# Attention, a gated mixing layer and routed experts on one core: weights turned one step later, mixing from row differences

**Profile.** How to read it: one execution, slowest core, us unless ns; L and a number is a source line. 1 busy time by engine, 2 the same in 40 slices (tenths; PEclk the granted TensorE clock), 3 DMA queues, 4 the chain that set the end, 5 groups by cost and what they waited for, 6 DMA issues and landing times.

```text
span 1230.5 us, 23943 instructions
## 1 busy us (share of the span) xinstructions
PE 1114.4 (91%) x9010; PEld 860.6 (70%) x9011; DVE 764.0 (62%) x1624; ACT 590.1 (48%) x1057; POOL 417.8 (34%) x494
## 2 busy tenths in 40 slices
PE   5999999889898989989999999984799999999996
PEld 4888888778888878888888898973444444444442
DVE  6999999998898998999999978003301010100100
ACT  3576675766665776776777576320011111111111
POOL 0334544444444444444545344320111111111111
PEclk8899999999999999999999899986799999999998
DMA  6810011100100110000000000007532623421010
GB/s 139 244 29 17 16 27 37 34 11 20 34 20 13 41 34 21 14 2 7 9 14 2 14 2 8 7 14 286 180 122 77 250 80 139 157 78 34 33 34 4
DMA packets 81745, 70.96 MB, mean 58 GB/s; under 512 B 61991, under 2 KB 61991, under 8 KB 81642
## 3 DMA queue, kind: packets, MB, share of 16 engines
q1 hardware_dynamic: 77586, 58.26, 15.3%
q0 software_dynamic: 4000, 11.28, 2.7%
q10 hardware_dynamic: 56, 0.02, 0.0%
HBM read 60.08 MB, written 11.27 MB: 58 GB/s over the span
## 4 chain that ended last, share of the span: by engine, by line
PE 77%; ACT 12%; issue 5%; SPq 2%; POOL 1%; DMA 1%; DVE 1%; ACTq 0%; POOLq 0%; DVEq 0%
PE PM L1093 16%; PE SIX L1212 13%; PE PM L1228 10%; PE PM L1090 10%; PE SIX L1045 8%; PE SIX L1016 6%; ACT BIG L657 4%; PE SIX L1031 4%; ACT BIG L645 3%; PE SIX L1228 2%; PE SIX L1120 2%; PE SIX L1222 2%; ACT BIG L651 1%; ACT MT L677 1%; ACT MT L678 1%
## 5 line engine op out<-in xcount | busy, mean ns | idle before, releaser
L833 DVE MAX8 TOP<-BIG 128x8 f32<-128x576 f32 x576 | 405.7, 745 | 27.7 <-ACT BIG L651 27.6
L842 DVE MATCH_REPLACE8 BIG<-TOP,BIG 128x576 f32<-128x576 f32 x432 | 316.9, 740 | 0.0
L518 POOL TENSOR_TENSOR BIG<-BIG 128x576 f32<-128x576 f32 x144 | 200.1, 1410 | 132.2 <-ACT BIG L640 132.2
L1093 PE MATMUL PM<-XM,WMIX 128*128 128x128 f32 (+3 forms) x1632 | 226.5, 294 | 2.8 <-ACT XT L696 1.7
L1093 PEld LDWEIGHTS PM<-XM,WMIX 128*128 128x128 f32 x1632 | 209.4, 198 | 8.5 <-ACT XT L696 1.9
L964 DVE TENSOR_SCALAR WMIX<-SIX 128x512 f32<-128x512 f32 x22 | 15.2, 691 | 270.5 <-PE SIX L1212 270.5
L1212 PE MATMUL SIX<-BIG,WMIX 128*128 x352 | 160.4, 599 | 5.5 <-ACT WMIX L770 4.6
L1090 PE MATMUL PM<-KSQ,WMIX 128*128 128x128 f32 (+3 forms) x1088 | 145.4, 288 | 0.0
L1090 PEld LDWEIGHTS PM<-KSQ,WMIX 128*128 128x128 f32 x1088 | 134.4, 191 | 3.5
L1228 PE MATMUL PM<-BIG,WMIX 128*128 x288 | 129.6, 593 | 0.0
L651 ACT ACTIVATE BIG<-SIX 128x1152 f32<-128x1152 f32 x72 | 81.4, 1130 | 87.7 <-PE SIX L1016 76.3
(11 more groups left out here) (128 smaller groups left out, 1091.2 us busy)
## 6 DMA issues: line engine op xcount, KB each, us to landing
BIG<-in_moe_w SPq DMA_DIRECT2D x16, 2048.0 KB, 13.2
x_rows<-XROW SPq DMA_DIRECT2D x24, 192.0 KB, 2.1
BIG<-in_k SPq DMA_DIRECT2D x32, 128.0 KB, 2.4
BIG<-in_q SPq DMA_DIRECT2D x32, 128.0 KB, 2.6
BIG<-in_v SPq DMA_DIRECT2D x32, 128.0 KB, 2.4
WMIX<-in_moe_w_k SPq DMA_DIRECT2D x1, 2048.0 KB, 8.9
WMIX<-in_moe_w_v SPq DMA_DIRECT2D x1, 2048.0 KB, 16.1
WMIX<-in_moe_w_r SPq DMA_DIRECT2D x1, 1024.0 KB, 11.1
```

The lines of the kernel that those rows point to most:

```text
L518: nc.gpsimd.tensor_tensor(P[:, t, :], SC[n % 3][:, t, :], P[:, t, :], ALU.subtract).then_inc(sub_done, 1)
L833: nc.vector.max(TOP[:, n % 2, t, 8 * r:8 * r + 8], src[:, t, :]).then_inc(top, 1)
L842: nc.vector.match_replace(WK[:, t, :], TOP[:, n % 2, t, 8 * r:8 * r + 8], src[:, t, :], NEG).then_inc(top, 1)
L1093: last = nc.tensor.matmul(o, (wk if kind == "k" else wr)[:, c, f * 128:(f + 1) * 128], XM[:, at % 2, "kr".index(kind), c, 0:n], start=(c = ...
```

**Timings so far.**

| | before |
|---|---|
| median of 3 runs | 1235.16 us (1235.08 to 1248.55) |
| the profiled execution, its time and its span | 1232.29 us, 1230.5 us |
| mean granted TensorE clock | 0.963 |
| PE busy | 1114.4 us (91%) |
| DVE busy | 764.0 us (62%) |
| ACT busy | 590.1 us (48%) |
| POOL busy | 417.8 us (34%) |
| chain that ended last | PE 77%, ACT 12%, issue 5% |

**Computes.**

```python
scores = scale * q @ k.T                       # 4 batches, 8 heads, 576 x 576, head size 64
mask = scores >= kth                           # kth: the 32nd largest of each row
attn = softmax(where(mask, scores, -1e9))
x = attn @ v                                   # as 4 x 576 x 512

x_prev = x shifted down by one row, first row zero
xk = mu_k * x + (1.0 - mu_k) * x_prev
xr = mu_r * x + (1.0 - mu_r) * x_prev
x1 = sigmoid(xr @ w_r) * (maximum(xk @ w_k, 0) ** 2 @ w_v)      # w_k 512 x 1024, w_v 1024 x 512

logits = x1 @ w_gate                           # 8 experts; a local gate decides whether a row
e = argmax(logits) or the row before's expert  # takes a fresh expert or the previous row's
out = softmax(logits)[e] * (maximum(x1 @ w1[e], 0) @ w2[e])
```

**Patch.** P becomes two buffers, used in turn, and turning, the product with V and the output's eviction are done for step k-2 in slot k instead of for step k-1. The places A, B and C become A and B with new budgets; jobs X become ready one slot later, and job results are evicted at other points of ScalarE's order. The mixing computes x - x_prev once on GpSimd; ScalarE multiplies it by mu_k and by mu_r, and GpSimd adds x_prev to each. A unit of mixing is now both mixed rows of one 128-column chunk, two units a slot (four mixed rows), where it was one mixed row, three a slot. The dummy matmuls write to a job's PSUM bank instead of PTR and PS. Some small tiles move into the space of others, and 1 - mu (`om`) is no longer computed.

```diff
-ROOM = {"A": 2.9, "B": 1.4, "C": 1.5}
-BUSY = {"A": 2.2, "B": 0.9, "C": 0.9}
-ENDS = {"A": 2, "B": 1, "C": 2}
+ROOM = {"A": 2.9, "B": 2.9}
+BUSY = {"A": 2.3, "B": 2.0}
+ENDS = {"A": 3, "B": 3}
...
-        todo.append(("X", q, 0, chunk_end(q) + 2))
+        todo.append(("X", q, 0, chunk_end(q) + 3))
...
+        PF = [sb(f"P{i}", [128, 2 * S]) for i in range(2)]
+        P = [t.rearrange("p (t s) -> p t s", t=2) for t in PF]
...
+            def difference(i, c):
+
+                u = MIX_PLACE[i, c]
+                _, t0, n, q = BLOCKS[i]
+                wait(pool, job_out, PLACE_OF["X", q, 0] + 1)
+                nc.gpsimd.tensor_tensor(DX[:, u % 2, 0:n], XT[:, c, 1 + t0:1 + t0 + n], XT[:, c, t0:t0 + n], ALU.subtract).then_inc(dx_done, 1)
+
+            def add_mix(i, c):
+
+                u = MIX_PLACE[i, c]
+                _, t0, n, _ = BLOCKS[i]
+                for w in range(2):
+                    wait(pool, mt_done, 2 * u + w + 1)
+                    if i > 1:
+                        wait(pool, job_done, last_job("kr"[w], i - 2) + 1)
+                    nc.gpsimd.tensor_tensor(XM[:, i % 2, w, c, 0:n], MT[:, u % 2, w, 0:n], XT[:, c, t0:t0 + n], ALU.add).then_inc(mix_done, 1)
...
                 products(k, "C")
+                products(k, "A1")
+                if k - 3 in SEEN:
+                    normalize(k - 3)
                 products(k, "A2")
+                products(k, "A3")
+                for n, u in enumerate(MIX_AT.get(k, [])):
+                    if n < 2:
+                        difference(*u)
+                for n, u in enumerate(MIX_AT.get(k, [])):
+                    add_mix(*u)
+                    if n + 2 < len(MIX_AT[k]):
+                        difference(*MIX_AT[k][n + 2])
                 if k - 2 in SEEN:
-                    normalize(k - 2)
...
+                    denominators(k - 2)
                 products(k, "B")
...
                     wait(act, topk_done, n + 1)
-                    wait(act, tr_done, n)
-                    nc.scalar.activation(P[:, t, :], SC[n % 3][:, t, :], ACT.Relu, bias=NB[:, n % 2, t, 1:2], scale=-HUGE).then_inc(relu_done, 1)
+                    wait(act, tr_done, n - 1)
+                    nc.scalar.activation(P[n % 2][:, t, :], SC[n % 3][:, t, :], ACT.Relu, bias=NB[:, n % 2, t, 1:2], scale=-HUGE).then_inc(relu_done, 1)
...
+                wait(act, dx_done, u + 1)
+                wait(act, mix_done, 2 * (u - 1))
+                for w in range(2):
+                    nc.scalar.activation(MT[:, u % 2, w, 0:n], DX[:, u % 2, 0:n], ACT.Copy, scale=mu[:, w, c:c + 1]).then_inc(mt_done, 1)
...
             for k in range(NSLOTS):
                 if 0 < k <= NSTEPS:
                     relu(k - 1)
+                job_evicts(k, "C")
                 if k + 1 < NSTEPS:
                     scores_out(k + 1)
-                job_evicts(k, "C")
+                if 0 <= k - 2 < NSTEPS:
+                    turned_out(k - 2)
+                job_evicts(k, "A1")
                 if 0 < k <= NSTEPS:
                     exponent(k - 1, 0)
                 job_evicts(k, "A2")
                 if 0 < k <= NSTEPS:
                     exponent(k - 1, 1)
                 job_evicts(k, "A3")
-                for u in MIX_AT.get((k, "A"), []):
+                if 0 <= k - 2 < NSTEPS:
+                    outputs_out(k - 2)
+                for u in MIX_AT.get(k, []):
                     mix_terms(*u)
-                if 0 < k <= NSTEPS:
-                    turned_out(k - 1)
                 job_evicts(k, "B")
-                for u in MIX_AT.get((k, "B"), []):
-                    mix_terms(*u)
-                if 0 < k <= NSTEPS:
-                    outputs_out(k - 1)
...
             for k in range(NSLOTS):
                 if k + 1 < NSTEPS:
                     scores(k + 1)
+                if 0 <= k - 2 < NSTEPS:
+                    turn(k - 2)
                 job_parts(k, "A")
                 if k < NSTEPS:
-                    idle(k, "A", PTR[:, 0, :])
-                if 0 < k <= NSTEPS:
-                    turn(k - 1)
+                    idle(k, "A")
+                if 0 <= k - 2 < NSTEPS:
+                    with_v(k - 2)
                 job_parts(k, "B")
                 if k + 1 < NSTEPS:
-                    wait(pe, s_ready, k + 2)
-                    idle(k, "B", PS[:, 0, :])
-                if 0 < k <= NSTEPS:
-                    with_v(k - 1)
-                job_parts(k, "C")
-                if k + 1 < NSTEPS:
-                    idle(k, "C", PS[:, 0, :])
+                    idle(k, "B")
```

More of the change, by code:

```diff
@@ L98, in parts_of @@
     return [{"K": 0.45, "Q": 0.45, "T": 0.25, "X": 0.45, "l": 1.4, "g": 0.45}[kind]]
-ROOM = {"A": 2.9, "B": 1.4, "C": 1.5}
-BUSY = {"A": 2.2, "B": 0.9, "C": 0.9}
-ENDS = {"A": 2, "B": 1, "C": 2}
-UNITS = [(w, c) for w in range(2) for c in range(DC)]
+ROOM = {"A": 2.9, "B": 2.9}
+BUSY = {"A": 2.3, "B": 2.0}
+ENDS = {"A": 3, "B": 3}
 KQ_FIRST = [(kind, g, 0) for g in range(2) for kind in "KQT"]
@@ L132, in available @@
         kind, at, x, ready = job
-        if k < ready or kind == "X" and k == ready and place != "C":
+        if k < ready or kind == "X" and k == ready and place != "B":
             return False
         if kind == "X":
-            return all(mixed.get((i, w, c), k) < k for i in overwritten(at) for w, c in UNITS)
+            return all(mixed.get((i, c), k) < k for i in overwritten(at) for c in range(DC))
         if kind in "kr":
-            w = 0 if kind == "k" else 1
             before = at == 0 or all(("v", at - 1, y) in finished for y in range(packed(at - 1, DC)[1]))
-            return before and all(mixed.get((at, w, c), k) < k for c in range(DC))
+            return before and all(mixed.get((at, c), k) < k for c in range(DC))
         if kind == "v":
@@ L150, in schedule @@
     while todo or started:
-        for place in "ABC":
+        for place in "AB":
+            done = 0
             room = min(room, 0.0) + ROOM[place]
@@ L170, in schedule @@
                     finished[job[:3]] = (k, place)
[L171 to L175, removed]
+                    where = (k, ("A1", "A2", "A3")[min(done, 2)]) if place == "A" else (k, "B") if done == 0 else (k + 1, "C")
+                    done += 1
+                    evict.setdefault(where, []).append(len(order) - 1)
+                    drained[job[:3]] = k if place == "A" else k + 1
+                    at = where[0]
                     if job[0] == "k":
@@ L179, in schedule @@
                         scaled[job[1], job[2]] = at
[L180 to L191, removed]
+        free = 2 if k <= NSTEPS else DC
+        for i, (b, t0, n, q) in enumerate(BLOCKS):
+            for c in range(DC):
+                if free and (i, c) not in mixed and drained.get(("X", q, 0), k + 1) <= k and all(
+                        finished.get((kind, i - 2, x), (k + 1, ""))[0] <= k
+                        for kind, total in (("k", FC), ("r", DC)) for x in range(packed(i - 2, total)[1] if i > 1 else 0)):
+                    mixed[i, c] = k
+                    units.setdefault(k, []).append((i, c))
+                    free -= 1
+            if any((i, c) not in mixed for c in range(DC)):
+                break
         k += 1
         assert k < 2 * NSTEPS
-    return order, fill, evict, units, max(k, NSTEPS + 2) + 1
+    return order, fill, evict, units, max(k, NSTEPS + 3) + 1
 JOBS, FILL, EVICT, MIX_AT, NSLOTS = schedule()
@@ L218 @@
 SEEN = {chunk_end(q): i for i, q in enumerate(CHUNKS)}
-PLACES = ("C", "A2", "A3", "B")
+PLACES = ("C", "A1", "A2", "A3", "B")
 def seen_at(n):
@@ L285, in build @@
         mu = sb("mu", [128, 2, DC])
-        om = sb("om", [128, 2, DC])
         wg = sb("wg", [128, DC, E + 1])
-        zero_row = sb("zero_row", [1, DM])
         WEXP = DC * FF + FC * DM
@@ L310, in build @@
         WK = carve(2 * S).rearrange("p (t s) -> p t s", t=2)
-        PF = carve(2 * S)
-        P = PF.rearrange("p (t s) -> p t s", t=2)
         PT = carve(9 * 128).rearrange("p (c x) -> p c x", c=9)
+        PF = [sb(f"P{i}", [128, 2 * S]) for i in range(2)]
+        P = [t.rearrange("p (t s) -> p t s", t=2) for t in PF]
         TOP = sb("TOP", [128, 2, 2, TOPK])
@@ L323, in build @@
         MT = sb("MT", [128, 2, 2, NMAX])
+        DX = sb("DX", [128, 2, NMAX])
         XM = sb("XM", [128, 2, 2, DC, NMAX])
@@ L327, in build @@
         X1T = sb("X1T", [128, DC, S])
+        zero_row = X1T[0:1, 0, 0:DM]
         XROW = sb("XROW", [128, 2, DM])
@@ L343, in build @@
         MX = sb("MX", [RC, B * CH])
[L344 to L348, removed]
+        XRF = XR.rearrange("p n h d -> p (n h d)")
+        EQ = XRF[0:RC, 0:B * CH * E].rearrange("p (i e) -> p i e", e=E)
+        EX = XRF[0:RC, B * CH * E:2 * B * CH * E].rearrange("p (i e) -> p i e", e=E)
+        FK = XRF[0:RC, 384:384 + 2 * B * CH].rearrange("p (n i) -> p n i", n=2)
+        SM = XRF[0:RC, 432:432 + 3 * B * CH].rearrange("p (n i) -> p n i", n=3)
```

(65 more changed lines are left out.)

**Estimate beforehand.** The prediction took VectorE to set the attention stage's pace, with TensorE close behind. From 1235 us it took 25 us of waits off and added 2 us for the extra slot: 1212 us, between 1195 and 1234 us 8 times in 10.

**After the run.** Faster: a run takes 2.6% less time than it did.

The changed kernel takes 1202.88 us (1202.12 to 1205.16, 4 runs) where the kernel before takes 1235.12 us in the same comparison: a ratio of 0.9738, with a 95% interval of 0.9684 to 0.9791. The forecast was 1212 us, inside its range of 1195 to 1234 us; the gain is 32 us and not 23.

The account below looks back on a forecast made before the run.

Parts of the forecast that it names:

- The turn and the product come a step later and wait for nothing fresh.: Attention stage: with two weight buffers, turn and product with V, a step later, need nothing just made; no separate size.
- relu can follow its bound at once.: ScalarE in the attention stage: relu starts right at its bound, where it began at 740.49 us for one ready at 734.87.
- The denominators should then be early enough, so most of the 26.0 us goes.: Attention stage, 20 to 760 us: most of VectorE's 26.0 us for denominators, in 16 waits, vanishes.
- Only 25 of the 42 us.: VectorE's waits for denominators and scores, together 42 us: about 25 us gained, as TensorE's full slots last as long as VectorE's.
- Neither is the limit, so I count nothing for: Mixing: ScalarE loses 136 products (some 40 us), GpSimd gains 68 differences (some 32 us); no gain or loss counted.
- the forecast 40 us: ScalarE's mixing: 136 products fewer, about 0.3 us spacing each, some 40 us less work.
- 2 us for the extra slot at the end.: End of the attention stage: jobs already run 60.86 us after VectorE's last reciprocal; the extra slot adds 2 us.
- The strongest other side, 1262 us,: Later X jobs and GpSimd-ScalarE lockstep delay evictions; 42 us stay, tail grows 10 us or more; chance of over 2% slower 0.08.

**Why the prediction was right, and where it was not.**

The time was forecast at 1212 us and came at 1202.88 us, from 1235.12 us. The direction held, and the place too: the attention stage ends at 735.90 us of the span instead of 766.12 us, and nothing else moved by more than half a microsecond. Behind that, one step of the mechanism was wrong, one effect was put at nothing, and the gain of the stage was taken too small.

**The main cause.** The attention stage got 30.2 us shorter, in two parts. The first is the order that the later turn allows: TensorE turns right after the scores and ScalarE copies the turned weights right after the scores' eviction, so that the first place's jobs cover the copy. With the later turn alone, in the old order, the kernel took 1240.35 us (ratio 1.0047 to the kernel before); with the turn and its copy then moved to the head of the slot, and nothing else but the bank of the first place's dummy matmuls, 1224.19 us (0.9914). That is 16 us, and the stage ended 16.7 us earlier. Neither the second buffer nor the delay pays without the order, and the order needs both: with one buffer the changed kernel took 1298.33 us, because relu then waited 204.7 us for the transposes. The second part is the new mixing: with the old mixing put back in the changed kernel the stage ended at 748.69 us instead of 735.90 us, 12.8 us later.

The reverse test points the same way but is not as clean. With turn, copy, product and output's eviction all put late again in the changed kernel it took 1233.01 us, ratio 0.999. That is a loss of 30 us, more than the 16 us of the order. The product stood there behind more jobs than in the kernel before, GpSimd waited 114.3 us for outputs, and about half of the loss stands in slots with a lowered TensorE clock.

**"The turn and the product come a step later and wait for nothing fresh."** This is the step that failed. The product still needs a copy made in its own slot. The delay alone removed TensorE's 16.2 us of waiting for exp and raised its waiting for the copy from 20.7 to 35.1 us. It is where the turn stands in the slot that decides, and the prediction did not name this part of the diff. The Trainium skill ("Perfetto Trace Analysis", section "Optimization Strategy") says that a gap that repeats on the engine that should be saturated can mean that there is not enough space for the next tile, in the number of buffers or the size of tiles. This case agrees in part: a second buffer was needed, but with the delay alone it moved TensorE's wait to the next thing in the same slot (the 35.1 us above).

**"relu can follow its bound at once."** It did not, as a rule. Before, relu began 5.6 us after its bound in the step whose bound was ready at 735 us; after, 4.8 us in the step at 727 us. Over all 72 steps the distance fell from 4.0 to 3.3 us on average, and relu began within 0.6 us of its bound in 14 steps, where it had done so in 3. ScalarE still evicts an output first, and waits 82.7 us for it over the stage, against 82.6 us before.

**"The denominators should then be early enough, so most of the 26.0 us goes."** Right: 8.1 us are left, and the wait for scores fell from 15.9 to 8.9 us. The second buffer and the delay did not do it: with the later turn alone the denominators still cost 25.5 us, with the early turn as well 15.4 us.

**Only 25 of the 42 us.** VectorE's own waits fell from 41.9 to 17.0 us, so the term was exactly what was foreseen. But the stage ended 30.2 us earlier. From 20 us to the last bound VectorE was also busy for 5.6 us less, 704.1 against 698.6 us, with the same instructions. Most of that is one of them: the small instruction that makes the bound takes 0.14 us in most steps but up to 1.17 us in others, and was busy for 19.2 us before (270 ns on average) and 14.4 us after (200 ns). What makes its longer records long is not shown. MAX8 and MATCH_REPLACE8 did not change (their busy time fell by 0.2 us each). The other side of the same sum is TensorE: busy 681.6 us in that stretch before and 679.9 us after, so what went is its idle time, 64.5 us before and 36.0 us after. The reason given for taking only part of the 42 us, that TensorE's full slots last as long as VectorE's, therefore did not limit the gain.

**"Neither is the limit, so I count nothing for" ScalarE and GpSimd.** Wrong for ScalarE. It is busy for half of the span, but it stands between VectorE and its scores. The new mixing alone in the kernel before took 1222.11 us, ratio 0.9897, and the old mixing in the changed kernel took 1216.85 us, ratio 0.9866 against 0.9738 for the whole change: 11 us one way and 14 us the other (16 us by the ratios), with ScalarE's busy time 37 us lower, near the forecast 40 us. With the old mixing VectorE waited 14.5 us for scores, with the new 8.9 us. GpSimd was busy for 19 us more and not 32 us, as its sums also got shorter (434 ns for 128x128 against 456 ns). The second comparison has the same schedule of mixing in both kernels, so the number of rows a slot is not what made that difference. That the forecast was near in spite of this is partly luck: a gain that was left out for the mixing and a gain that was credited to the delay instead of the order left a miss of 9 us.

**2 us for the extra slot at the end.** The tail took 73.1 us against 72.7 us. It is not small by itself: with three places, three mixed rows a slot and the X jobs a slot later the tail took 82.6 us. With the turn put early as well it took 81.9 us, and 285 matmuls of k and r jobs were left over, against 230 in the changed kernel. Whether the merged places or the four mixed rows a slot keep it short was not separated.

**The strongest other side, 1262 us,** by held-back evictions and a longer tail, did not happen, but both parts of it exist: the tail of 82.6 us, and VectorE's 43.8 us of waiting for denominators when turn, copy, product and eviction were put late. The figure itself was loosely built: a tail longer by 10 us gives 1245 us, and nothing was named for the other 17 us.

What stays open: the merged places were measured only together with the new eviction points and four mixed rows a slot. The change with the old mixing and the early turn in three places came at 0.9866 and 0.9914, with intervals that overlap, and the split by stage rests on one profiled execution each. Why the clock was lowered more often in some of these kernels is open too.

**What to carry to other kernels.**

To defer a stage by one step breaks its wait for fresh data, but a chain of engine, copy, engine that stays packed in one slot only shifts the wait; put the first link at the head of the slot, with independent work over the copy, and then count the buffers that this needs. An engine that is half busy still costs time when what it does in order stands ahead of the eviction that the pacing engine waits for, so price its work by what comes behind it and not by its share. After each such move compare the stage's end and the tail apart: a gain in the steps can be given back in jobs that are left over.

**What the runs showed of the hardware that was not expected.**

More work on GpSimd did not slow VectorE. GpSimd was busy 436.7 us instead of 417.8 us, with 68 differences more, and MAX8 took 744 ns on average against 745, MATCH_REPLACE8 739 ns against 740. The Trainium skill ("SBUF — State Buffer", section "SBUF: two separate sides") describes a port pair that the two share and that one instruction holds as a whole: on VectorE's side one in a two-port mode or, against a GpSimd instruction that reads SBUF, one with two SBUF inputs. The trace shows no such hold here: had the added GpSimd instructions held VectorE up, these means would have risen, and they did not.

The longest slot of the changed kernel is one at half the TensorE clock. From 675 to 685 us the granted clock was 0.50 (1.2 of 2.4 GHz) and TensorE was busy all the time. The bounds around it are at 669.42 and 686.09 us, 16.67 us apart where an undisturbed slot takes 9.71 us. VectorE waited 2.42 us for denominators and 4.27 us for scores in it, which is nearly all of the difference. Eight transposes of the weights took 1.97 us at this clock, and 1.09 us ten us later at full clock:

```profile
675.42 0.20 DVE L861 RECIPROCAL RD<-DEN 128x8 f32<-128x8 f32 x1 [2.42 <-POOL DEN L523]
...
684.12 1.97 PE L1040 MATMUL SIX<-C,P 128*128 128x128 f32 x8
...
685.41 0.76 DVE L842 MAX8 TOP<-BIG 128x8 f32<-128x576 f32 x1 [4.27 <-ACT BIG L660]
...
694.45 1.09 PE L1040 MATMUL SIX<-C,P 128*128 128x128 f32 x8
```

The kernel before has the same late in the stage: a clock of 0.50 from 700 to 710 us and a slot of 15.41 us. Just ahead of each fall TensorE was less busy, 3.29 of 5 us from 660 us in the changed kernel and 3.73 of 5 us from 690 us in the kernel before. What sets the clock no run here shows.
